# Second feed-forward of an attention and feed-forward program: the passes over each ramp tile in two halves, and TensorE's tiles in the lower part of the on-chip memory

### What does this kernel compute?

```python
def _attn_ref(q, k, v, p):            # q, k, v: 8 x 8 x 576 x 64; p: 8 x 8 x 32 x 64
    p_packed = sm_attn(p, k, v)
    return sm_attn(q, p_packed, p_packed)

def _moe_ref(x, w_gate, w_val, w_out):            # 4608 tokens, 512 -> 1536 -> 512
    g = x @ w_gate
    return (g * (1.0 / (1.0 + np.exp(-g))) * (x @ w_val)) @ w_out

def _moe2_ref(x, w_in, w_out):                    # 4608 tokens, 512 -> 2048 -> 512
    h = x @ w_in
    g = np.where(h >= 1, h, np.where(h <= -1, 0.0, (h + 1) ** 2 / 4))
    return g @ w_out
```

### What was edited?

The diff has five parts.

1. **Ramp as a maximum.** VectorE clips the tile to -1..1, ScalarE squares (clip + 1)/2 in place, and VectorE takes the larger of that and the tile itself: above 1 the tile is larger than the square, elsewhere the square is. The Relu (`over`) and its tiles and semaphore are gone.
2. **Passes in two halves, a group apart.** The step `ramp` becomes `sum` (VectorE's `total`), `first` (`clip`, the square) and `second` (the maximum, `g3h`, `g3l`). The new function `passes` puts `first` of this tile and `second` of the tile before. In every group the copies out of PSUM (`keep`) and the sum stand ahead of the passes.
3. **Token splits spread.** `cut_x` becomes `cut_x_hi` and `cut_x_lo`, the second one group behind the first, both behind the passes. `prep` is cut in seven steps instead of four, two of them (5 and 6) in the pair that uses them, and `mix_x` and `cut_wo3` are spread likewise; half of the `wo3l` subtractions move from GpSimd to VectorE.
4. **Unit 0 of a block's first pair later.** TensorE does it behind P2 and P6 of the next pair instead of ahead of them.
5. **Memory.** All tiles that TensorE reads get places below 192 KB (`xh` at 150 to 171 KB, `xl0` at 171 to 192 KB, `xl1` at 126 to 147 KB); `wi_raw`, `x12`, `x3`, `kept`, `total`, `clip` and `o_sb` go to the top. Tiles over `x3_2` and `x3_3` are now only `o_sb` and the second block's loads, so `gated_done` waits for the sends of `x3_0` and `x3_1` alone, and the others are waited for at the stores and at `load_x`.

```diff
-            for k in range(4):
+            for k in range(7):
                 at[5 + 2 * k].append(("prep", 0, k))
-            at[7].append(("load_x", 0))
+            at[6].append(("load_x", 0))
             for k in range(4):
                 at[10 + k].append(("mix_x", 0, k))
             for k in range(7):
-                at[14 + k].append(("cut_x", 0, k))
+                at[14 + k].append(("cut_x_hi", 0, k))
+                at[15 + k].append(("cut_x_lo", 0, k))
         if r == 0:
...
+    def passes(self, q, k):
+
+        self.put("first", q, k)
+        if self.half_done:
+            self.put("second", *self.half_done)
+        self.half_done = q, k
+        for args in self.next_lo:
+            self.put("cut_x_lo", *args)
+        for args in self.next_hi:
+            self.put("cut_x_hi", *args)
+        self.next_lo, self.next_hi = self.next_hi, []
...
+        for q in range(PAIRS):
+            block = q // NPAIR + 1
             if q:
                 self.product(q - 1, "P4")
+                self.put("sum", q - 1, 3)
+            self.product(q, "P1")
+            self.put("keep", q, 0)
+            if q:
+                self.passes(q - 1, 3)
+            self.prep(q + 1, 0)
+            self.prep(q, 5)
+            if q + 2 < NPAIR:
+                self.put("load_wo3", q + 2)
+            if q and (q - 1) % NPAIR:
+                self.unit(q - 1, 0)
+
+            self.product(q, "P2")
+            self.put("sum", q, 0)
+            self.product(q, "P6")
+            self.put("keep", q, 1)
+            self.passes(q, 0)
+            self.prep(q + 1, 1)
+            self.prep(q, 6)
+            if q < NPAIR:
+                self.put("cut_wo3", q, 0)
+            if block < BLOCKS and q % NPAIR == 2:
+                self.put("load_x", block)
+            if q:
+                if (q - 1) % NPAIR == 0:
+                    self.unit(q - 1, 0)
+                self.unit(q - 1, 1)
+
+            self.product(q, "P5")
+            self.put("keep", q, 2)
+            self.product(q, "P7")
+            self.put("keep", q, 3)
+            self.put("sum", q, 1)
+            self.passes(q, 1)
+            self.prep(q + 1, 2, 3)
...
+        o_sb = [right(f"o_sb{n}", [P, BANK]) for n in range(NO)]
+        right("behind_o_sb", [P, 256])
+        kept = [right(f"kept{n}", [P, TT]) for n in range(4)]
+        total, clip = ([right(f"{name}{n}", [P, TT]) for n in range(2)] for name in ("total", "clip"))
+        x_raw, xl = [[x] for x in right_pair("xl0", [P, 7, 2, TT])]
         xh = right("xh", [P, 7, 2, TT], F32R)
-        x_raw, xl = [[x] for x in right_pair("xl0", [P, 7, 2, TT])]
-        x12 = right("x12", [P, 2, TT])
-        kept = ring("kept", 4, [P, TT])
...
-            x3_sent(q)
+            for n in range(2):
+                q.wait_ge(f"x3_{n}", 16 * (B * HALVES // NX3))
...
-                elif name == "ramp":
+                elif name == "first":
                     n, k = args
                     t = 4 * n + k
-                    q.wait_ge("const", 5)
-                    q.wait_ge("g", t)
-                    q.wait_ge("sum", t + 1)
-                    e.activation(over[:, :], total[t % 2][:, :], ACT.Relu, bias=minus[:, :]).then_inc(sems["over"], 1)
+                    q.wait_ge("const", 4)
                     q.wait_ge("clip", t + 1)
-                    e.activation(quad[:, :], clip[t % 2][:, :], ACT.Square, bias=half[:, :], scale=0.5
+                    e.activation(clip[t % 2][:, :], clip[t % 2][:, :], ACT.Square, bias=half[:, :], scale=0.5
                                  ).then_inc(sems["quad"], 1)
+                elif name == "second":
+                    n, k = args
+                    t = 4 * n + k
                     if t >= GR:
                         q.wait_ge("unit", used(t - GR))
                     q.wait_ge("g", t + 1)
                     e.activation(gh[t % GR][:, :], ramp_raw[t % GR][:, :], ACT.Copy).then_inc(sems["gh"], 1)
                 elif name == "cut_wo3":
-                    n, = args
+                    n, c = args
+                    f = pair(n)[c]
...
                     q.wait_ge("product", made(n, ("P2", "P7", "P3", "P4")[k]))
-                    q.wait_ge("over", t - 1)
+                    q.wait_ge("g", t - 1)
                     e.tensor_tensor(total[t % 2][:, :], bank[0 if k == 1 else 1][:, 0:TT], kept[(0, 2, 1, 3)[k]][:, :],
                                     ALU.add).then_inc(sems["sum"], 1)
-                    q.wait_ge("quad", t - 1)
+                elif name == "first":
+                    n, k = args
+                    t = 4 * n + k
                     q.wait_ge("sum", t + 1)
                     e.tensor_scalar(clip[t % 2][:, :], total[t % 2][:, :], -1.0, 1.0, ALU.max, ALU.min
                                     ).then_inc(sems["clip"], 1)
+                elif name == "second":
+                    n, k = args
+                    t = 4 * n + k
                     if t >= GR:
                         q.wait_ge("unit", used(t - GR))
-                    q.wait_ge("over", t + 1)
                     q.wait_ge("quad", t + 1)
-                    e.tensor_tensor(ramp_raw[t % GR][:, :], quad[:, :], over[:, :], ALU.add
+                    e.tensor_tensor(ramp_raw[t % GR][:, :], clip[t % 2][:, :], total[t % 2][:, :], ALU.max
                                     ).then_inc(sems["g"], 1)
+                elif name == "cut_wo3" and args[1]:
+                    n, c = args
+                    f = pair(n)[c]
+                    q.wait_ge("wo3_hi", 2 * n + c + 1)
+                    e.tensor_tensor(wol3[:, f, :], wo3_raw[:, f, :], woh3[:, f, :].bitcast(F32), ALU.subtract
+                                    ).then_inc(sems["wo3_lo1"], 1)
                 elif name == "store":
...
```

146 lines of the change are left out of this document (63 added, 83 removed), and 2 rows, old and new, of the table SEMS.

### What did one profiled run look like?

The page is one execution under the profiler, slowest core; times in us unless marked ns, Lnnn a source line. Parts: engine busy times, 40 slices in busy tenths (PEclk is TensorE's granted clock), DMA queues, the critical chain, the costliest instruction groups (busy, mean ns, idle before and its releaser), DMA issues.

```text
span 1640.7 us, 27295 instructions
## 1 busy us (share of the span) xinstructions
PE 1531.4 (93%) x10520; PEld 1355.8 (83%) x10520; DVE 1000.3 (61%) x1928; ACT 810.4 (49%) x1721; POOL 694.9 (42%) x649
## 2 busy tenths in 40 slices
PE   5999999999999999998988799889979989997998
PEld 3898988989898988998877688778868878886887
DVE  3575656556575656675565657566665756666564
ACT  3533333333333333333656566566566656656664
POOL 1532222323232222332666556445545644554563
PEclk8999999999999999999999999999999999999999
DMA  9533443432433331322221120030112003011101
GB/s 304 163 107 113 134 137 112 136 122 95 137 107 113 134 107 54 131 91 93 90 61 30 60 69 26 26 116 27 39 57 73 26 27 116 27 39 53 38 26 39
DMA packets 151489, 141.75 MB, mean 86 GB/s; under 512 B 9536, under 2 KB 138560, under 8 KB 151360
## 3 DMA queue, kind: packets, MB, share of 16 engines
q1 hardware_dynamic: 151360, 140.01, 26.4%
HBM read 121.11 MB, written 18.87 MB: 85 GB/s over the span
## 4 chain that ended last, share of the span: by engine, by line
PE 50%; DVE 24%; ACT 21%; issue 3%; DMA 1%; DVEq 1%; POOL 0%; ACTq 0%; SPq 0%
PE bank L422 44%; DVE g3l_raw L862 6%; ACT quad L695 6%; ACT over L693 5%; DVE total L852 4%; PE bank L506 3%; DVE clip L856 3%; ACT g3h L700 3%; DVE wi_lo_raw L821 3%; ACT wi_hi L668 3%; ACT kept L686 2%; DVE xl L840 2%; DVE wi_lo_raw L819 2%; DVE wi_lo_raw L825 1%; PE bank L436 1%
## 5 line engine op out<-in xcount | busy, mean ns | idle before, releaser
L924 POOL TENSOR_TENSOR g3l<-g3l_raw,g3h 128x384 fp32r<-128x384 f32 x192 | 202.3, 1054 | 396.6 <-ACT g3h L700 393.0
L903 POOL TENSOR_TENSOR yl<-yl_raw,yh 128x288 fp32r<-128x288 f32 x192 | 155.8, 811 | 462.1 <-ACT yh L653 462.1
L422 PE MATMUL bank<-xh,wi_hi 128*128 128x384 f32 x672 | 239.9, 357 | 76.1 <-ACT kept L686 42.8
L648 ACT ACTIVATE yl_raw<-bank 128x288 f32<-128x288 f32 x192 | 78.9, 411 | 339.6 <-PE bank L422 339.6
L422 PE MATMUL bank<-yh,woh 128*128 128x288 f32 x768 | 238.6, 311 | 0.0
L422 PE MATMUL bank<-wo3h,g3h 128*128 128x512 f32 x576 | 228.1, 396 | 8.0 <-ACT o_sb L714 8.0
L422 PE MATMUL bank<-xh,wi_lo 128*128 128x384 f32 x672 | 231.8, 345 | 0.0
L422 PE MATMUL bank<-xl,wi_hi 128*128 128x384 f32 x672 | 230.8, 344 | 0.0
L422 PE MATMUL bank<-a_hi,g_hi 128*128 128x288 f32 x768 | 229.1, 298 | 0.0
L422 PE MATMUL bank<-wo3h,g3l 128*128 128x512 f32 x576 | 227.3, 395 | 0.0
L422 PE MATMUL bank<-a_hi,g_lo 128*128 128x288 f32 x768 | 226.8, 295 | 0.0
(11 more groups left out here) (88 smaller groups left out, 3174.4 us busy)
## 6 DMA issues: line engine op xcount, KB each, us to landing
w_raw<-w_gate SPq DMA_DIRECT2D x48, 512.0 KB, 3.5
w_raw<-w_val SPq DMA_DIRECT2D x48, 512.0 KB, 4.5
wi_raw<-w_in SPq DMA_DIRECT2D x96, 256.0 KB, 3.1
k_in<-kT SPq DMA_DIRECT2D x16, 576.0 KB, 5.4
q_in<-qT SPq DMA_DIRECT2D x16, 576.0 KB, 7.2
x_scratch<-x SPq DMA_DIRECT2D x16, 576.0 KB, 3.3
out<-o_sb SPq DMA_DIRECT2D x36, 256.0 KB, 2.2
v_in<-v_rows SPq DMA_DIRECT2D x8, 1024.0 KB, 7.6
```

The costliest lines, as they stand in the source:

```text
L422: done = e.matmul(out, a, b, start=first and c == 0, stop=last and c == n - 1, skip_group_check=again)
L648: e.activation(y[s % YH][:, :], bank[j % NBANK][:, 0:HALF], ACT.Tanh, scale=0.5).then_inc(sems["tanh"], 1)
L903: e.tensor_tensor(yl[s % YH][:, :], y[s % YH][:, :], yh[s % YH][:, :].bitcast(F32), ALU.subtract).then_inc(sems["yl"], 1)
L924: e.tensor_tensor(gl[t % GR][:, :], ramp_raw[t % GR][:, :], gh[t % GR][:, :].bitcast(F32), ALU.subtract).then_inc(sems["gl"], 1)
```

### How long did it take before?

| what | value |
|---|---|
| median of 3 runs | 1640.54 us |
| the profiled execution's own time | 1642.5 us |
| its span (first to last instruction) | 1640.7 us |
| TensorE, matmuls busy | 1531.4 us (93%) |
| VectorE busy | 1000.3 us (61%) |
| ScalarE busy | 810.4 us (49%) |
| GpSimd busy | 694.9 us (42%) |
| mean granted TensorE clock, as a share of full speed | 0.982 |

### What happened to the run time?

The edit saved 5.5% of the run time.

The changed kernel takes 1550.17 us (median of 4 runs, 1548.52 to 1551.72), the kernel before, beside it, 1640.57 us (1639.9 to 1641.47). The ratio is 0.9448, with a 95% interval of 0.9432 to 0.9465. The profiled execution took 1550.07 us, with a span of 1548.3 us, which answers to the earlier trace rows. I forecast 1551 us.

A forecast was written before the change was run, and what follows sets the result against it. TensorE, unbroken until the second feed-forward, loses 116.0 us there to waits and what follows from them. Savings of 33.6 + 41.0 + 12.3 + 3.0 = 89.9 us from 1642.5 give 1552.6, by the median 1551 us; range 1531 to 1580.

The forecast's parts named there:

- 48 ordinary pairs: Second feed-forward's steady pairs: the 0.90 us lost per pair goes, 0.20 us left for late low weights; 33.6 us saved.
- five block ends: TensorE's waits at block ends, mainly for VectorE's sum behind input splits: loss falls from 10.7 to 2.5 us each, 41.0 saved.
- block 0: Start of the second feed-forward: ScalarE's first copy no longer waits for x3's send; 7 of 19.3 us left, 12.3 saved.
- places: Tiles TensorE reads, moved below 192 KB: their matmuls get slightly faster, 3 us saved, bounds -2 and 6.7.
- The base of 15.74 us: TensorE's time for a pair where nothing holds it: seven products of 1.06 us and four units of 2.08 us.
- the window of 6.3 us: TensorE's way from P7's end to the next P1, into which the 5.6 to 5.8 us chain to the low weights fits.
- By itself that is worth nothing: Removing ScalarE's 192 Relus: worth nothing alone, since ScalarE is busy 86.5 of 143.8 us; it only shortens the chain.
- I count it equal: VectorE's maximum in the ramp: same operation on two tiles as the sum it replaces (591 ns), so equal in time.
- and its half clock: Block 0's first products: the run loses its 2.5 us wait for a copy and TensorE's stretch at half clock.
- it all hides: Rival, chance 0.12: GpSimd's chain always fits and VectorE's splits fall in the slack; only block 0 keeps 4 us; 1526 us.
- a new chain: Rival, chance 0.13: low weights come 0.5 us late for P1 per pair, block ends keep 6 us; 1582 us.
- the lock of VectorE and GpSimd: Rival, the slower case, chance 0.03: VectorE and GpSimd exclude each other, each pair 2.5 us late; 1661 us.

### Why was the prediction right, and where it was not?

The time came out 1 us from the forecast. That it came so near is luck: the pairs, places included, gave 12 us more than forecast, the ends of blocks and block 0 together 12 us less. By the changed kernel's own rows:

| term | forecast saving | measured saving |
|---|---|---|
| 48 ordinary pairs | 33.6 (0.70 each) | 49.0 (16.64 - 15.62 = 1.02 each) |
| five block ends | 41.0 (10.7 to 2.5) | 34.5 (10.7 to 3.8) |
| block 0 | 12.3 (19.3 to 7) | 7.2 (19.3 to 12.1) |
| places | 3.0 | in the first line; about 2 for `xh`, the rest open |
| sum | 89.9 | 90.7 |

*Ordinary pairs.* The mechanism was right: copies first and halves apart take away the wait for the copy. Two sizes were off. The base of 15.74 us was 0.12 too high for the changed kernel. For the kernel before it was not: there the last pair runs without a wait, and it takes 15.80 us.

```profile
1608.30 0.34 PE L422 MATMUL bank<-xh,wi_hi 128*128 128x384 f32 x1
...
1624.10 0.34 PE L422 MATMUL bank<-xh,wi_hi 128*128 128x384 f32 x1
```

The same pair takes 15.58 us in the changed kernel. So the matmuls themselves come a little closer together now. The 1.7 ns of those that read `xh` make 0.05 us a pair; what makes the rest is open. And of the 0.2 us left for the low weights ahead of P1 nothing came; the window of 6.3 us held, with 0.8 to 1.1 us to spare where I had worked out 0.5 to 0.7. The runs with the passes in one group and with the Relu show how near it was.

*The Relu.* "By itself that is worth nothing" failed. Undone alone it costs 19 us. I had argued from ScalarE's busy share, though my own walk had the chain to P1 at 0.5 to 0.7 us of slack. A Relu of 0.61 us in that chain, and the longer passes that come with it, use up even the 0.8 to 1.1 us that there were. The argument from busy time and the one from the chain stood side by side, and the second was the right one.

*The maximum.* "I count it equal" was right for the operation and wrong for the time. It takes 828 ns in the mean where the sum took 591, as VectorE and GpSimd meet more often, and `clip` takes 737 in one block where it took 641. This is what I had named as a sign of the slower case. It cost little; my reading, argued and not shown, is that the halves give each pass a whole group of TensorE's work as slack.

*Block ends.* The places were right, the sums behind the splits and behind the weight sums; the size was 3.8 instead of 2.5 us. Of this 0.7 is unit 0 put off. I had said that the 1.6 us wait for a stored tile goes "as unit 0 comes 4.2 us later", with tenths as the price. The run with it put back has no such wait either and is 5 us faster, so it was a price alone.

*Block 0.* The two waits behind the weights' load came as walked: 2.07 and 1.21 us, 3.3 for the 3.5 to 4. But from the first product to P2 of pair 1 it is 779.25 - 763.86 = 15.4 us, and the eight products were to take near 12. Of the 3.4 us between, 1.18 are the wait ahead of P2, which I had named and left out of the 12, and some 2 are matmuls that come slower. The step that failed is "and its half clock": it was said to go, and a clock of 0.67 stayed. For the ends of blocks I had called short waits too short for that; there the clock did hold at 1.00, but here waits of 2.07 and 1.21 us stood ahead of the lower one. Beyond that four pairs of block 0 lost 0.4 to 1.4 us each, and the end of block 0 lost 2 us more than the others. GpSimd is the one that is late in block 0: its first low weights are done 0.05 or 0.06 us ahead of P1 in five of seven pairs, where later blocks have 0.80 to 1.10. The splits of the second matrix's weights come on top there on both engines, as this one of VectorE at the end of block 0:

```profile
894.70 1.76 DVE L903 TENSOR_TENSOR wo3l<-wo3l_raw,wo3h 128x512 fp32r<-128x512 f32 x1
```

I had called all this small waits in eight pairs.

*Places.* I took 3 us for the place below 192 KB. The saving of about 2 us is there, and the reason I had for it is not.

The rivals: "it all hides" was wrong at both ends of blocks and block 0; "a new chain" did not come true in this kernel, where the first low weights hold P1 only four times, 0.8 us in all, and a block end keeps 3.8 us and not 6, but it is what the run with one group shows; the lock of VectorE and GpSimd shows in the means of maximum and `clip`, and does not decide while the slack holds.

### What carries over to other kernels?

An edit that takes an operation out of a chain can't be priced by how busy its engine is. Ask how much slack the chain has to the next fixed point on the engine that sets the time, and what else grows with it: here 0.8 to 1.1 us of slack did not cover a Relu of 0.6, and it cost 19 us. In this kernel the order of the copies mattered most where another engine had a backlog, and edits of order didn't add up: the halves and the copies cost 69 and 26 us undone one by one and 130 undone together; with the splits and the Relu (25 and 19) the single ones make 139, and the whole change brought 90. And work moved from one engine to another stands ahead of something there too: with two splits on GpSimd VectorE's sums came in time and GpSimd's low weights 2.7 us late.

### What did the hardware show that I had not expected?

A VectorE instruction with two SBUF inputs is held until GpSimd's is done and is stretched by as much: 0.55 us became 1.65 beside a low part of the weights (at 1104.55 in the changed kernel) and 2.22 beside a split of 768 columns. Half of the maxima take no more than 549 ns and the longest 1656, so the mean of 828 is a mix of free and held ones. TensorE's granted clock fell at the start of the part with waits of only 2.07 and 1.21 us and 1.72 us of work in the 5.0 that hold them (769.0 to 774.0), while at the ends of blocks waits of 0.92 and 1.53 us, ten microseconds apart, left it at 1.00. And the matmuls that read `xh` take 1.7 ns less from start to start with the new places, whether `xh` lies above 192 KB or below; with one more tile of four bytes a partition ahead of weights and ramp tiles (the kernel with the Relu) they had lost most of the 1.7 ns again, which I can't explain.
